# Attention and two MLPs on one core: y written in the dense head layout with 32-row products, and a unit's preparation moved up by nine half slots

**Trace summary.** How to read it: one execution, slowest core, us unless ns; L and a number is a source line. 1 busy time by engine, 2 the same in 40 slices (tenths; PEclk the granted TensorE clock), 3 DMA queues, 4 the chain that set the end, 5 groups by cost and what they waited for, 6 DMA issues and landing times.

```text
span 1170.5 us, 17782 instructions
## 1 busy us (share of the span) xinstructions
PE 1048.6 (90%) x7112; PEld 852.7 (73%) x7112; DVE 566.0 (48%) x800; ACT 464.8 (40%) x845; POOL 412.5 (35%) x282
## 2 busy tenths in 40 slices
PE   0563889799969997999799999999999999999998
PEld 0463668677857785777578788888888888888886
DVE  2863893589269736965694464222222222222221
ACT  3545653554364446443752463322222222222221
POOL 1573762355136423633362372221222212222121
PEclk9767999999999998999899999999999999999999
DMA  9206001410340042005000720101001010000000
GB/s 354 109 13 204 1 2 47 134 65 1 85 159 2 1 162 82 1 1 162 28 2 7 242 89 15 54 1 55 1 1 55 1 54 1 1 27 1 27 1 27
DMA packets 25809, 66.58 MB, mean 57 GB/s; under 512 B 2688, under 2 KB 12160, under 8 KB 25728
## 3 DMA queue, kind: packets, MB, share of 16 engines
q1 hardware_dynamic: 25728, 65.45, 16.1%
HBM read 51.28 MB, written 9.44 MB: 52 GB/s over the span
## 4 chain that ended last, share of the span: by engine, by line
PE 68%; DVE 18%; issue 6%; ACT 4%; SPq 1%; DMA 1%; POOL 0%; DVEq 0%; POOLq 0%; ACTq 0%
PE acc L440 8%; PE acc L441 8%; PE acc L442 8%; DVE scores L745 7%; PE bank L468 6%; PE bank L467 6%; PE bank L466 6%; PE hid L426 4%; PE hid L428 4%; PE hid L427 4%; PE bank L349 3%; DVE gates L721 3%; ACT scores L519 2%; DVE queries L732 2%; PE bank L375 2%
## 5 line engine op out<-in xcount | busy, mean ns | idle before, releaser
L925 POOL TENSOR_TENSOR g_lo<-prod,g_hi 128x512 fp32r<-128x512 f32 x72 | 93.0, 1292 | 347.5 <-ACT g_hi L654 347.5
L918 POOL TENSOR_TENSOR g_lo<-act_tmp,g_hi 128x512 fp32r<-128x512 f32 x96 | 128.2, 1335 | 245.6 <-ACT g_hi L613 227.3
L834 DVE TENSOR_TENSOR sig<-sig,bank 128x512 f32<-128x512 f32 x72 | 49.5, 688 | 275.4 <-ACT sig L648 275.4
L889 POOL TENSOR_TENSOR keys<-keys,gates 128x512 f32<-128x512 f32 x82 | 127.9, 1559 | 119.6 <-PE bank L349 77.3
L349 PE MATMUL bank<-right_q,keys 128*64 128x64 f32 x2304 | 97.5, 248 | 78.8 <-ACT right_q L540 40.3
L349 PEld LDWEIGHTS bank<-right_q,keys 128*64 128x64 f32 x2304 | 87.4, 159 | 103.3 <-issue 97.5
L426 PE MATMUL hid<-x_hi,win_hi 128*128 128x512 f32 x288 | 123.1, 428 | 26.0 <-DVE act_tmp L822 14.6
L654 ACT CAST g_hi<-prod 128x512 fp32r<-128x512 f32 x72 | 44.7, 621 | 247.8 <-PE acc L442 247.8
L745 DVE COPY_PREDICATED scores<-mask,bank 64x512 f32<-64x512 int32 x144 | 133.2, 925 | 10.1 <-PE bank L349 8.2
L613 ACT CAST g_hi<-act_tmp 128x512 fp32r<-128x512 f32 x96 | 59.7, 622 | 175.4 <-DVE act_tmp L822 175.1
L440 PE MATMUL acc<-g_hi,wout_hi 128*128 128x512 f32 x288 | 121.8, 423 | 4.3 <-POOL g_lo L918 4.3
(11 more groups left out here) (78 smaller groups left out, 1932.4 us busy)
## 6 DMA issues: line engine op xcount, KB each, us to landing
gates<-in_f_dram SPq DMA_DIRECT2D x12, 512.0 KB, 4.9
queries<-in_q_dram SPq DMA_DIRECT2D x12, 512.0 KB, 5.7
keys<-in_k_dram SPq DMA_DIRECT2D x12, 512.0 KB, 7.9
q_tok<-in_q_tok_dram SPq DMA_DIRECT2D x6, 768.0 KB, 5.6
k_tok<-in_k_tok_dram SPq DMA_DIRECT2D x6, 768.0 KB, 7.0
values<-in_v_tok_dram SPq DMA_DIRECT2D x6, 768.0 KB, 6.8
x_dram<-x_out SPq DMA_DIRECT2D x6, 768.0 KB, 4.1
x_raw<-x_dram SPq DMA_DIRECT2D x6, 768.0 KB, 5.5
```

The lines of the kernel that those rows point to most:

```text
L889: pool.tensor_tensor(kl, kl, right.broadcast_to([P, BP // 2 * P // (2 * m), m]), ALU.mult).then_inc(k_scaled, 1)
L918: pool.tensor_tensor(g_lo[:, c % RING, :], act_tmp[:, 2 + c % 2, :], g_hi[:, c % RING, :].bitcast(F32), ALU.subtract).then_inc(g_lo_done, 1)
L925: pool.tensor_tensor(g_lo[:, c % RING, :], prod[:, c % 2, :], g_hi[:, c % RING, :].bitcast(F32), ALU.subtract).then_inc(g_lo_done, 1)
```

**Old kernel.**

- time, median of 3 runs: 1171.5 us (1171.49 to 1172.91)
- the profiled execution: time, span: 1172.41 us, 1170.5 us
- PE busy: 1048.6 us (90%)
- DVE, ACT, POOL busy: 566.0, 464.8, 412.5 us
- mean granted TensorE clock: 0.955 of full speed

**Task.**

```python
def _attn_ref(q, k, v, f_logit):                 # q, k, v, f: (4, 8, 768, 48)
    f = 1.0 / (1.0 + np.exp(-f_logit))
    state = np.zeros((B, H, D, D))
    for t in range(S):
        state = f[:, :, t, :, None] * state + np.einsum('bhd,bhe->bhde', k[:, :, t], v[:, :, t])
        y[:, :, t] = np.einsum('bhd,bhde->bhe', q[:, :, t], state)

def reference(...):
    x = attn_out.transpose(0, 2, 1, 3).reshape(3072, 384)
    h = x @ w_in                                  # 384 -> 2048
    g = np.where(h >= 1, h, np.where(h <= -1, 0, (h + 1) ** 2 / 4))
    x = g @ w_out                                 # 2048 -> 384
    g = x @ w_gate; val = x @ w_val               # 384 -> 1536
    return (g * (1 / (1 + np.exp(-g))) * val) @ w2_out
```

**Change tried.** y is written by products of 32 output rows straight into the dense rows (384 rows as 3 column blocks of 128 rows in one bank); q and v are laid out so that a pair of heads is 96 = 3 x 32 rows. Without a state a pair takes 4 products, with a state 3 more. y is split into high and low parts from PSUM, one batch at a time; the copy, the DMAs and `x_out`'s part in it are gone. y comes before the transposed keys. The diagonal, the sigmoid and the gating stand in half slots -9 to 0, so in the stage before; in stage 0 unit 1's are three half slots late, as its first places fall into half slot 0. In the head, the token layouts are loaded first and in two halves, the masks later.

```diff
-H_SIGMOID, H_OWN, H_GATED, H_DIAG, H_PLACE = 0, 0, (1, 2), 2, (3, 4)
-H_STEP = (4, 5, 6, 7, 8, 9, 11, 12, 13, 14, 16, 17, 18, 19)
+H_OWN = (-9, -8)
+H_DIAG = (-8, -7)
+H_PLACE = (-6, -5, -4, -3)
+H_SIGMOID = (-2, -1)
+H_GATED = (-1, 0)
+H_STEP = (1, 3, 5, 7, 8, 9, 10, 12, 13, 14, 15, 17, 18, 19)
-H_Y = (22, 23, 24, 25)
-H_Y_OUT = (23, 24, 25, 26)
-H_TK = (20, 20, 21, 21)
-H_TK_OUT = (21, 21, 22, 22)
-H_KV = 26
-H_X_HI, H_X_LO = 29, 30
+H_Y = (21, 21, 22, 22)
+H_Y_OUT = (21, 22, 22, 23)
+H_TK = (23, 23, 24, 24)
+H_TK_OUT = (24, 24, 25, 25)
+H_KV = 25
+THIRDS = (((0, 0),), ((R // 2, 0), (R, 1)), ((R + R // 2, 1),))
+Q = P // 4
+def turns(m, h):
+    if m < 0:
+        return [(0, h)] + [(1, p) for p in range(H_FIRST, H_FIRST + 3) if h == HS - 1]
+    now = []
+    if m + 1 < UNITS:
+        p = h - LATE if m == 0 else h
+        if m == 0 and h == 0:
+            now += [(1, i) for i in range(H_FIRST + 3, p)]
+        now.append((m + 1, p))
+    if m + 2 < UNITS and h - HS >= H_FIRST:
+        now.append((m + 2, h - HS))
+    return now
...
 # TensorE, outputs(a, b)
-                    pe.matmul(o[:, p * P:(p + 1) * P], state_apart[:, x].rearrange("p e d -> p (e d)"),
-                              queries[:, x], start=(p == 0), stop=False)
-            for p in range(PAIRS):
-                for e in range(2):
-                    x, d = b * PAIRS + p, b * DM + (2 * p + e) * D
-                    last = pe.matmul(o[rows(e), p * P:(p + 1) * P], values[:, d:d + R], scores[:, x, e],
-                                     start=(a == 0 and p == 0), stop=(p == PAIRS - 1))
+            def place(p, t):
+                kc, r = divmod(3 * p + t, 4)
+                return of(a, i)[Q * r:Q * (r + 1), kc * P:(kc + 1) * P]
+            if a > 0:
+                for p in range(PAIRS):
+                    for t in range(3):
+                        x = b * PAIRS + p
+                        pe.matmul(place(p, t), state_apart[:, x, Q * t:Q * (t + 1)], queries[:, x],
+                                  start=(3 * p + t < 4), stop=False)
+            for p in range(PAIRS):
+                for t in range(3):
+                    x = b * PAIRS + p
+                    col, e = THIRDS[t][0]
+                    pe.matmul(place(p, t), values[:, x, col:col + Q], scores[:, x, e],
+                              start=(a == 0 and 3 * p + t < 4), stop=False)
+            for p in range(PAIRS):
+                x = b * PAIRS + p
+                col, e = THIRDS[1][1]
+                last = pe.matmul(place(p, 1), values[:, x, col:col + Q], scores[:, x, e], start=False, stop=True)
...
 # ScalarE
-            act.copy(o, bank[fill(a, y0(a) + b) % 3][:, :]).then_inc(act_took, 1)
-            act.wait_ge(moved, 16 * len(MOVES) * (a + 1))
-            act.copy(x_hi[a % 2][:, :, :], x_out[:, :, :]).then_inc(x_hi_done, 1)
+            o = x_hi[a % 2][:, :, b * P:(b + 1) * P]
+            act.copy(o, bank[fill(a, Y0 + b) % 3][:, 0:DM].rearrange("p (c t) -> p c t", c=KC)).then_inc(x_hi_done, 1)
...
 # VectorE
-            dve.tensor_tensor(x_lo[a % 2][:, :, :], x_out[:, :, :], x_hi[a % 2][:, :, :].bitcast(F32), ALU.subtract
+            y = bank[fill(a, Y0 + b) % 3][:, 0:DM].rearrange("p (c t) -> p c t", c=KC)
+            dve.tensor_tensor(lo, y, hi.bitcast(F32), ALU.subtract).then_inc(x_lo_done, 1)
...
 # SyncE, the head
-        sp.dma_start(mask[:, :], masks).then_inc(const_in, 16)
+        load_tok(0)
         sp.dma_start(eye[:, :], ident).then_inc(const_in, 16)
         load_f(0)
         load_q(0)
         load_k(0)
-        load_tok(0)
+        sp.dma_start(mask[:, :], masks).then_inc(mask_in, 16)
```

More of the change, by code:

```diff
@@ L32 @@
 PIECE = 2 * DM
-TK0 = STEPS
-KV0 = TK0 + 2 * B
+Y0 = STEPS
+TK0 = Y0 + B
+KV0 = TK0 + B
 FILLS = KV0 + 2
 LAST_FILLS = STEPS + B
-DVE_A_UNIT, ACT_A_UNIT = STEPS + 2, 2 * B
+DVE_A_UNIT, ACT_A_UNIT = STEPS + 2, B
 SCALED_A_UNIT = 2 + STEPS
-H_SIGMOID, H_OWN, H_GATED, H_DIAG, H_PLACE = 0, 0, (1, 2), 2, (3, 4)
-H_STEP = (4, 5, 6, 7, 8, 9, 11, 12, 13, 14, 16, 17, 18, 19)
-H_LAST_MERGE = 21
-H_Y = (22, 23, 24, 25)
-H_Y_OUT = (23, 24, 25, 26)
-H_TK = (20, 20, 21, 21)
-H_TK_OUT = (21, 21, 22, 22)
-H_KV = 26
-H_STATE = 27
-H_STATE_PLACE = 28
-H_X_HI, H_X_LO = 29, 30
-HS = 32
+HS = 32
+H_OWN = (-9, -8)
[4 more added lines that the diff above has]
+H_STEP = (1, 3, 5, 7, 8, 9, 10, 12, 13, 14, 15, 17, 18, 19)
+H_LAST_MERGE = 21
+H_Y = (21, 21, 22, 22)
[3 more added lines that the diff above has]
+H_KV = 25
+H_STATE = 26
+H_STATE_PLACE = 27
+H_FIRST = -9
+LATE = 3
+THIRDS = (((0, 0),), ((R // 2, 0), (R, 1)), ((R + R // 2, 1),))
+Q = P // 4
 def ladder(h):
     return [k for k in range(STEPS) if H_STEP[k] == h]
+def turns(m, h):
[10 more added lines that the diff above has]
+    return now
 def fill(a, i):
     return a * FILLS + i
-def y0(a):
-    return TK0 + B if a < UNITS - 1 else TK0
 def merges(a, s):
     return sum(STEPS if 0 < b < UNITS - 1 else STEPS - 2 for b in range(a)) + s
[L78 to L89, removed]
 def build(nc, f, q, k, qt, kt, v, w_in, w_out, w_gate, w_val, w2_out, masks, ident, x1, out):
@@ L162, in build @@
     gate, val = bank[0:2], [bank[2], hid[0]]
-    const_in = sem("const_in")
+    const_in, mask_in = sem("const_in"), sem("mask_in")
     f_in, q_in, k_in = ([sem(f"{n}_in{g}") for g in range(2)] for n in "fqk")
-    qt_in, kt_in, v_in = sem("qt_in"), sem("kt_in"), sem("v_in")
+    qt_in, kt_in = ([sem(f"{n}_in{g}") for g in range(2)] for n in ("qt", "kt"))
+    v_in = sem("v_in")
     w1_in, w2_in = [sem(f"w1_in{i}") for i in range(W1N)], [sem(f"w2_in{i}") for i in range(W2N)]
@@ L234, in load_tok @@
             if a > 0:
-                sp.wait_ge(diag_done, a)
-            sp.dma_start(q_tok[:, :], qt[a]).then_inc(qt_in, 16)
-            sp.dma_start(k_tok[:, :], kt[a]).then_inc(kt_in, 16)
+                sp.wait_ge(diag_done, 2 * a)
+            for g in range(2):
+                sp.dma_start(tok_group(q_tok, g), tok_group(qt[a], g)).then_inc(qt_in[g], 16)
+                sp.dma_start(tok_group(k_tok, g), tok_group(kt[a], g)).then_inc(kt_in[g], 16)
         def load_v(a):
@@ L241, in load_v @@
                 sp.wait_ge(filled, fill(a, 0))
[L242 to L251, removed]
+            sp.dma_start(values[:, :, :], v[a]).then_inc(v_in, 16)
         def store_x1(m):
@@ L270, in _ @@
         load_k(0)
-        load_tok(0)
+        sp.dma_start(mask[:, :], masks).then_inc(mask_in, 16)
+        for i in range(W1N // 2):
+            sp.dma_start(win[i][2][:, :, :], w_in[i]).then_inc(w1_in[i], 16)
         load_v(0)
-        for i in range(W1N):
+        for i in range(W1N // 2, W1N):
             sp.dma_start(win[i][2][:, :, :], w_in[i]).then_inc(w1_in[i], 16)
@@ L475, in project2 @@
             project(chunk2(u, c), c, wo, c == 0, c == FC2 - 1, (UNITS + u) * KC)
[L477 to L480, removed]
+        pe.wait_ge(const_in, 16)
+        pe.wait_ge(cleared, 3)
+        for h in range(H_FIRST, HS):
+            for a, place in turns(-1, h):
+                attention(a, place)
         for m in range(UNITS):
@@ L483, in _ @@
                 hidden(m, c)
-                if m + 1 < UNITS:
-                    attention(m + 1, 2 * c)
+                for a, place in turns(m, 2 * c):
+                    attention(a, place)
                 if c >= LAG:
@@ L489, in _ @@
                     project1(m - 1, c - LAG + FC1)
-                if m + 1 < UNITS:
-                    attention(m + 1, 2 * c + 1)
+                for a, place in turns(m, 2 * c + 1):
+                    attention(a, place)
         for u in range(UNITS):
@@ L509, in sigmoid, with place_diag @@
             act.activation(t, t, ACT.Sigmoid).then_inc(gates_done, 1)
[L511 to L516, removed]
+        def place_diag(a, b):
+            if b % 2 == 0:
+                act.wait_ge(diag_done, 2 * a + b // 2 + 1)
+            if b == 0 and a > 0:
+                act.wait_ge(filled, fill(a - 1, TK0))
+            for x in range(PAIRS):
                 for e in range(2):
-                    bp = g * BP // 2 + x
+                    bp = b * PAIRS + x
                     last = act.activation(scores[:, bp, e], eye[:, :], ACT.Copy, scale=diag[:, 2 * bp + e:2 * bp + e + 1])
@@ L560, in place_state @@
             for e in range(2):
-                act.copy(state_apart[rows(e), :, e, 0:D], state[rows(e)]).then_inc(state_placed, 1)
-        def split_x(a):
-            act.wait_ge(moved, 16 * len(MOVES) * (a + 1))
-            if a >= 2:
-                act.wait_ge(h_ready, chunk1(a - 1, 0))
-            act.copy(x_hi[a % 2][:, :, :], x_out[:, :, :]).then_inc(x_hi_done, 1)
-        def attention(a, h):
-            if h == H_SIGMOID:
-                for g in range(2):
+                act.copy(state_apart[rows(e), :, e * D:(e + 1) * D], state[rows(e)]).then_inc(state_placed, 1)
+        def attention(a, h):
+            for b in range(B):
+                if H_PLACE[b] == h:
+                    place_diag(a, b)
```

(67 more changed lines are left out.)

74 lines of the change are left out of this document (30 added, 44 removed).

**Estimate beforehand.** TensorE was taken to bound the kernel from the first hidden product on, a chain through all engines before it. 1171.5 - 22 - 48 + 5 + 10 gave 1116, with stage 0 perhaps giving some 1112 us, range 1088 to 1138.

**After the run.** Faster: a run takes 6.1% less time than it did.

The kernel after takes 1100.4 us (median of 4 runs, 1098.95 to 1101.37) against 1171.5 us: a ratio of 0.9389, 95% interval 0.9377 to 0.9401. The profiled execution took 1098.95 us with a span of 1097.1 us.

What follows compares the result with a forecast made beforehand.

Steps and rivals of the forecast that it cites:

- y's products: y's 32-row records, now 56 a batch instead of 24: 2.0 to 3.4 us a batch, plus 10 us over 20 batches.
- The head, forecast at minus 22: Time before the first hidden product: it was to come at about 76 us instead of 98.3, minus 22.
- The wait of 11 us for x's low part: In the head, PE's 10.99 us wait for x_lo goes, with y split from PSUM per batch before the transposed keys.
- The other 11 us: In the head, tokens loaded first: first ladder step about 7 us earlier, the next ones about 11.
- The first ladder step: In the head, expected about 7 us earlier because the tokens the diagonal waits for are loaded first.
- the second block of placings: The diagonal's second half, 4.79 us inside the head's ladder, counted in the next steps coming about 11 us earlier.
- The stages, forecast at minus 48: Stages 1 to 4: preparation moved into half slots 23 to 32 of the stage before, about 12 us saved each.
- 5 back for new waits: Plus 5 us in all, left for new small waits around the keys and the placing.
- all 9.6 us of standing a stage: PE's stand at each of five stage starts, laid to ScalarE's placing and VectorE's gating ahead of ladder and MLP activation.
- its price of 68 ns for a 64-row record: In y: 68 ns beside 124 for a 128-row record, so four 32-row ones should reach about 35 to 60 ns.
- The strongest way to slower: In y: 32-row records don't overlap, cost 124 ns each, 6.9 us a batch, 112 in all: about 1218 us; slower 0.04.
- Stage 0, forecast at no change: Stage 0 keeps its burst, all placing in half slot 0: nothing counted, though it may give some, so 1112 from 1116.

**Why the prediction was right.**

The forecast was 1112 us in a range of 1088 to 1138, and the kernel took 1100.4 us, a ratio of 0.9389. The time fell inside the range and the two places of the gain were the right ones. The sum was 12 us short: y's products had the wrong sign, which is some 18 us, and the head, which gave 4.5 us less than forecast, hid part of that.

The main cause of the outcome: stages 1 to 4, whose length is TensorE's work plus its stalls, took 388.3 us instead of 441.1. Two things made that. With y written the new way, the tokens handled in two halves and nothing else of the change, the kernel took 1136.7 us, 35.7 less than the kernel before beside it: 15.3 of them in the head, 21.3 in stages 1 to 4. Moving the diagonal, the sigmoid, the gating and the ladder's own half slots gave another 32.2 us (1132.6 us with them put back, 1100.4 without), 31.4 of them in stages 1 to 4. The order of the loads in the head makes up the remaining 4.

**The head, forecast at minus 22.** It was minus 17.5: the first hidden product came at 80.8 us and not at 98.3. The wait of 11 us for x's low part did go, as forecast. The other 11 us, from the tokens loaded first, gave only 6.5. The first ladder step was forecast 7 us earlier. With the placing left at its old half slots it came 7.5 us earlier (20.8 against 28.3 us, 3.9 of them in the kernel with y's new way alone, whose tokens come in halves, and 3.6 by the order of the loads). In the kernel after it came only 4.4 us earlier, at 23.9 us. The failed part is the claim that the second block of placings, 4.79 us inside the ladder, would be saved. It only moved ahead of the ladder: all 32 scaled copies ran from 9.24 to 18.69 us ahead of the sigmoid. With the old half slots, where one block stands inside the ladder, the first hidden product came at 79.5 us, no later than with the new ones.

**The stages, forecast at minus 48 for the moved half slots, with 5 back for new waits.** The mechanism was right: put back, ScalarE's placing made TensorE stand for 4.09 and 3.15 us in stage 1, one wait for each block of 16 copies, and the clock behind it fell: a ladder step took 1.97 us and not 1.15. With the diagonal alone put back the kernel was 27.1 us longer, with sigmoid and gating alone 10.1, the ladder's old half slots in both. As a whole the forecast also came out: outside the four of a stage's 16 chunks that hold y, the keys and the state, stages 1 to 4 became 43.9 us shorter (326.8 to 282.9), against 48 less 5. That it agrees so well is partly luck, for the move made only 31.4 of them, 7.9 a stage and not 12, and y's new way 12.4.

I had given all 9.6 us of standing a stage to ScalarE's placing and VectorE's gating themselves. The waits for the placing made 7.24. About 2 had another owner: GpSimd's product of the tokens ran beside VectorE's gating and slowed both (two gatings in 5.39 us). Moving that product alone in the kernel before gave 8.9 us (1163.5 against 1172.4). With y's new way these 2 us a stage were gone before any half slot was moved. Whether that is because no split of the whole of x stands at the stage's start any more, or because the token product is cut in halves, no run tells. Another 2 us a stage stayed as new small waits, where I had 5 us in all.

**y's products, forecast at plus 10.** This term had the wrong sign. From y's first record to the next MLP product a batch took 2.01 us before (24 records in the trace, two for each product) and 1.60 after (56), so 0.41 us less on 20 batches: minus 8. The four chunks of a stage that hold y, the keys and the state came out 9.0 us shorter in stages 1 to 4 together, 2.4 in each of the first three. The forecast expected the 32-row records to overlap, but put them at 35 to 60 ns; the 56 took 27.7 ns each. The step that failed is its price of 68 ns for a 64-row record: that is the length of a row, with the 0.27 us that the last record takes by itself, divided by 16. The starts of the records show that a record takes about 109 ns at each of the three widths, and that one, two or four run side by side: 111 ns a full-width record, 55 a 64-row one, 27 a 32-row one. With the same products sorted so that neighbours share their 32 rows, a batch took 2.47 us and the kernel 1118.4 us: 18.0 us more, which is 20 times the batch's 0.87 and half a microsecond.

The Trainium skill, TensorEngine Tiling (Array Packing), Key Properties, says that different tiles can load weights and multiply in parallel; the two orders agree with it. The same page, Theoretical Speedup, gives up to 4 times for a dimension of 32 or less, and this case agrees: four 32-row records start every 109 ns, where one full-width record starts every 111.

**The strongest way to slower, 1218 us.** It rested on 124 ns for a 32-row record that overlaps with nothing. No run shows one with nothing beside it, but records of the same 32 rows started 109 ns apart. As an estimate from that, 56 of them would take 6.1 us a batch, 4.5 more than measured, and 20 batches would make the kernel about 1190 us, slower than the one before. So the price was about right, and a full failure of the overlap would have eaten the gain. It did not come because the four groups of rows do run side by side; even the sorted order kept part of that.

**Stage 0, forecast at no change, perhaps a little less.** It is 2.9 us shorter, which hides a new stall. Unit 1's placings stood in one block of 9.45 us ahead of the stage's first square, from 88.69 us on, and TensorE stood for 16.02 us. With half of them drawn into the head and the rest set behind that square, the stand was 3.66 us and the kernel took 1093.7 us, 7.0 less than the kernel after beside it and the fastest of all.

**What to carry to other kernels.**

A block of small instructions that an engine runs in order ahead of another chain's next link delays that chain, wherever it is moved: here 32 copies of 9.5 us in all cost 7.2 us of waiting a stage, and set in one block ahead of stage 0's first square they made most of a wait of 16. Cut it into pieces that fit the slots, and ask for each piece what stands behind it. Give each stand of the bottleneck engine its owner before pricing the edit that should remove it: here a fifth of it came from a GpSimd product that ran beside VectorE's gating, not from the copies. And price a new shape of product from the starts of single records, not from a row's length divided by its count, and by its neighbours: the same 56 records took 1.60 or 2.47 us by their order alone.

**What the runs showed of the hardware.**

Records of fp32 products with 128 columns started 109 to 111 ns apart on the same output rows, whether they had 128, 64 or 32 of them. What the width changed is how many ran side by side: one, two or four. So 56 records of 32 rows took 27.7 ns each when successive products went to different groups of 32 rows, and 44 ns on average when three products in succession went to the same group.

VectorE's gating of 128 x 1024 took 1.2 us alone and up to 3.5 us beside GpSimd's elementwise work, whose own 1.29 us grew to 2.25. The Trainium skill, GPSIMD Engine Reference, Specifications, says that GpSimd shares its SBUF interfaces with VectorE and contends with VectorE instructions that have two SBUF inputs; the gating is one, and the trace agrees.

After a stand of 16.02 us TensorE's 512-column products started 0.42 us apart instead of 0.23, about half the rate, and the granted clock was 0.67 on average from 80 to 103 us; with the stand cut to 3.66 us it was 0.93 over the same stretch.
